# The order of the layers in a TensorE slot: second layer first

**Trace summary.** How to read it: one execution, slowest core, us unless ns; L and a number is a source line. 1 busy time by engine, 2 the same in 40 slices (tenths; PEclk the granted TensorE clock), 3 DMA queues, 4 the chain that set the end, 5 groups by cost and what they waited for, 6 DMA issues and landing times.

```text
span 766.9 us, 10572 instructions
## 1 busy us (share of the span) xinstructions
PE 728.8 (95%) x4340; PEld 642.9 (84%) x4340; DVE 361.2 (47%) x539; ACT 320.0 (42%) x498; POOL 72.4 (9%) x36
## 2 busy tenths in 40 slices
PE   1499999999999999999999999999999999999996
PEld 0288889999999999999888888888888888888884
DVE  5988677897877963447523122121221212122123
ACT  8795556876686665347232112221113211111110
POOL 0000000000000000000043000430106401011010
PEclk9999999999999999999999999999999999999998
DMA  9920110111120000014060033000230000000211
GB/s 285 277 63 1 42 33 31 42 25 39 43 63 1 1 21 2 1 43 124 1 194 15 0 96 94 4 15 1 75 103 15 14 1 15 0 15 1 55 42 44
DMA packets 41259, 37.12 MB, mean 48 GB/s; under 512 B 2567, under 2 KB 39670, under 8 KB 41206
## 3 DMA queue, kind: packets, MB, share of 16 engines
q1 hardware_dynamic: 41206, 36.39, 15.7%
HBM read 33.98 MB, written 2.38 MB: 47 GB/s over the span
## 4 chain that ended last, share of the span: by engine, by line
PE 92%; ACT 2%; DVE 2%; issue 1%; DMA 1%; SPq 0%; DVEq 0%; ACTq 0%
PE h_bank L1222 12%; PE h_bank L1224 12%; PE h_bank L1223 12%; PE o_s L1273 6%; PE o_s L1282 6%; PE o_s L1276 6%; PE x_bank L1282 4%; PE x_bank L1276 4%; PE x_bank L1273 4%; PE o_s L1234 3%; PE x_bank L1114 3%; PE x_bank L1120 2%; PE x_bank L1167 2%; PE h_bank L1219 2%; PE x_bank L1159 2%; PE x_bank L1184 1%
## 5 line engine op out<-in xcount | busy, mean ns | idle before, releaser
L1064 DVE SCALAR_TENSOR_TENSOR gel<-h_bank,geh 128x512 fp32r<-128x512 f32 x96 | 66.5, 693 | 294.1 <-ACT geh L836 294.1
L1222 PE MATMUL h_bank<-xh,wl 128*128 128x512 f32 (+1 forms) x528 | 186.4, 353 | 0.0
L836 ACT ACTIVATE geh<-h_bank 128x512 fp32r<-128x512 f32 x96 | 57.5, 599 | 301.4 <-PE x_bank L1282 157.5
L1224 PE MATMUL h_bank<-xh,wh 128*128 128x512 f32 (+1 forms) x528 | 179.9, 341 | 0.0
L1223 PE MATMUL h_bank<-xl,wh 128*128 128x512 f32 (+1 forms) x528 | 179.9, 341 | 0.0
L1222 PEld LDWEIGHTS h_bank<-xh,wl 128*128 128x128 f32 x528 | 99.9, 189 | 12.3
L1223 PEld LDWEIGHTS h_bank<-xl,wh 128*128 128x128 f32 x528 | 99.9, 189 | 12.2
L1224 PEld LDWEIGHTS h_bank<-xh,wh 128*128 128x128 f32 x528 | 99.7, 189 | 11.3
L681 POOL TENSOR_TENSOR wl<-w_raw,wh 128x768 fp32r<-128x768 f32 x24 | 44.1, 1841 | 515.3 <-ACT wh L808 515.2
L812 ACT ACTIVATE sp<-sp 128x512 f32<-128x512 f32 x48 | 30.3, 632 | 58.3 <-DVE sp L1000 58.3
L1000 DVE TENSOR_SCALAR sp<-h_bank 128x512 uint32<-128x512 uint32 x48 | 33.1, 689 | 31.2 <-PE h_bank L1224 29.6
(11 more groups left out here) (203 smaller groups left out, 1150.7 us busy)
## 6 DMA issues: line engine op xcount, KB each, us to landing
w_raw<-weights SPq DMA_DIRECT2D x96, 192.0 KB, 3.5
share<-shares SPq DMA_DIRECT2D x12, 256.0 KB, 3.4
b_v<-v_rows SPq DMA_DIRECT2D x5, 384.0 KB, 3.2
b_ai<-im_rows SPq DMA_DIRECT2D x4, 384.0 KB, 3.8
b_ar<-re_rows SPq DMA_DIRECT2D x4, 384.0 KB, 3.3
b_k<-k_rows SPq DMA_DIRECT2D x4, 384.0 KB, 3.3
b_q<-q_rows SPq DMA_DIRECT2D x4, 384.0 KB, 4.1
out_t<-acc SPq DMA_DIRECT2D x8, 192.0 KB, 2.5
```

The lines of the kernel that those rows point to most:

```text
L836: act.activation(geh[:, g % NG, :], tile_bank(g), ACT.Relu).then_inc(ge_hi, 1)
L1064: dve.scalar_tensor_tensor(gel[:, g % NG, :], tile_bank(g), 0.0, geh[:, g % NG, :].bitcast(F32), ALU.max, ALU.subtract).then_inc(ge_lo, 1)
L1222: pe.matmul(dst, w_l[:, k, :], xh[:, k, cols], start=k == 0, stop=False)
L1224: mm = pe.matmul(dst, w_h[:, k, :], xh[:, k, cols], start=False, stop=k == KC - 1)
```

**Old kernel.**

- time, median of 3 (us): 768.41 (767.77 to 770.22)
- profiled execution (us): 768.64, span 766.9
- TensorE matmul busy: 728.8 us, 95%
- TensorE weight load busy: 642.9 us, 84%
- VectorE busy: 361.2 us, 47%
- ScalarE busy: 320.0 us, 42%
- GpSimd busy: 72.4 us, 9%
- mean granted TensorE clock: 0.997

**Reference program.**

```python
def _attn_ref(q, k, v, a_re, a_im):          # 2 batches, 8 heads, 768 steps, head size 48
    for t in range(S):                       # a complex decaying state
        S_re, S_im = ar*S_re - ai*S_im + kv, ar*S_im + ai*S_re
        y[:, :, t] = einsum('bhd,bhde->bhe', q[:, :, t], S_re)

def _moe_ref(x, w_in, w_out):                # 1536 tokens, 384 -> 2048 -> 384
    h = x @ w_in
    g = maximum(h, 0) + log1p(exp(-abs(h)))  # softplus
    return g @ w_out

def _moe2_ref(x, domain_probs, w1, w2):      # 4 experts, 384 -> 1024 -> 384
    p = domain_probs / (domain_probs.sum(-1, keepdims=True) + 1e-09)
    for e in range(E):
        out += p[:, e:e+1] * (maximum(x @ w1[e], 0) @ w2[e])
```

**Patch.** In every slot but five TensorE's order was first layer of tile g, second layer of tile g-4, attention's products. It becomes second layer of tile g-4, first layer of tile g, attention's products. In the slots in which a pair's accumulation banks are turned over (20, 36, 52, 68, 84) the order stays first layer, attention, second layer. The other engines' programs are not touched.

```diff
             for g in range(-LEADS[0], TILES):
+                turn_of_pair = SF < g < S_TILES and g % SF == LAG
+                if g >= LAG and not turn_of_pair:
+                    outputs(g - LAG)
                 if g >= 0:
                     hidden(g)
-                if SF < g < S_TILES and g % SF == LAG:
-                    for p, s in stages_at(g):
-                        attention(p, s)
+                for p, s in stages_at(g):
+                    attention(p, s)
+                if turn_of_pair:
                     outputs(g - LAG)
-                else:
-                    if g >= LAG:
-                        outputs(g - LAG)
-                    for p, s in stages_at(g):
-                        attention(p, s)
```

**After the run.** New time over old: 1.0327, so slower.

| | before | after |
|---|---|---|
| time, median (us) | 769.02 (767.77 to 770.22) | 794.10 (793.40 to 795.05) |
| ratio to before | | 1.0327 (95% interval 1.0314 to 1.0340) |
| span of the profiled execution (us) | 766.9 | 791.9 |
| TensorE matmul busy (us) | 728.8 | 736.8 |
| mean granted TensorE clock | 0.997 | 0.998 |

The kernel is slower by 25.1 us, 3.3%; the forecast was 788 us, 777 to 799. The clock and the work of the other engines did not move (VectorE is busy for 361.4 us against 361.2, ScalarE for 319.1 against 320.0).

What follows compares the result with a forecast made beforehand. TensorE, busy for all 300.00 us in 450 to 750 us, was taken to bound the kernel, so every new wait adds in full: 768.4 + 9.7 (experts) + 10 (softplus layers) = 788 us, range 777 to 799.

Steps and rivals of the forecast that it cites:

- That nothing could be won: Wherever the change acts: TensorE has no waits there, so reordering the same matmuls wins nothing; faster 0.02, same 0.05, slower 0.93.
- The experts' bank reads: Expert blocks, slot f=3: six matmuls (1.36 us) instead of 15 cover VectorE's bank read; short by 0.9 us, 11 blocks, +9.7 us.
- The low part in the softplus network: Odd softplus slots: TensorE needs the low part, queued behind the sign step, too early; mean 0.25 us times 40, +10 us.
- the way to the other side: Whole kernel: block waits are covered and VectorE keeps up in odd slots, so nothing is exposed; 768 us, same 0.05.
- the forecast's own chain: Odd softplus slots: VectorE's sign step and low part end about 1.5 us after the first layer; six matmuls take 0.7 us.

**Why the prediction was right.**

**The main cause.** Taking the second layer first leaves TensorE's work as it was and shortens the time between a first layer and the next hand-over that waits on it: the second-layer matmuls that used to cover the other engines' work on the new tile have already been done. TensorE had no idle time in these stages (300.00 of 300.00 us busy before, 294.13 after), so nothing absorbs a shortfall, and the time went from 769.0 to 794.1 us. This is shown from both sides. With TensorE's new order kept and only VectorE's order changed, so that the low part of the activation and the reads of the output banks no longer queue behind work that waits for the newest first layer, the kernel took 775.8 us; the same edits under the old order took 769.2. With VectorE untouched and TensorE's old order put back in 51 of 183 slots, it took 769.2 us as well, with the other 132 in the new order.

**That nothing could be won** held: the matmuls are the same and TensorE had no idle time to fill. The 132 slots that cost nothing gained nothing either.

**The experts' bank reads.** The forecast set a chain of 2.25 us (ScalarE's Relu, VectorE's low part, VectorE's first bank read) against six matmuls, 1.36 us, that cover it. That makes TensorE 0.9 us late at 11 ends of blocks, 9.7 us. There are 11 waits. At one of them the pause is 0.81 us longer than the normal spacing of matmuls (458.53 - 457.49 - 0.23), a little less than forecast; the profile lists 0.65 of it as idle time. The slower restart told of below adds about 0.13, which makes 0.94 us. With the reads moved ahead alone the kernel took 783.7 us, 10.4 less, which is 11 x 0.94. The step was right. Its sum is 0.7 us small because the restart was left out; the shortfall itself was put slightly too high.

**The low part in the softplus network.** The forecast was 0.25 us on average over 40 odd slots, 10 us. Moving the low part ahead of the sign step alone took 8.9 us off; by the trace the 13 waits cost about 10.7 us (6.9 listed, and 0.29 more for each, see below). The size came out, but its distribution was wrong, and that it came out was luck. It was read from five slots between 240 and 280 us, where attention's products fill the slots; two of the five were said to be short by 0.6 us. After the change TensorE waits in one of these two, at 250.58 us, with a pause 0.50 us longer than normal (0.34 listed, and 0.16 that counts as busy). In the other one VectorE had been behind before the change: its sign step began 1.28 us after the slot's last first-layer matmul (251.15 to 252.43). After the change it begins 0.68 us behind it (255.46 to 256.14), and the low part is in time. That VectorE would keep up in this way was part of what the forecast had named as the way to the other side. In the four pairs whose slots have attention only 5 waits came, of about 0.3 us each. The other 8, of about 0.66 us, stand after 330 us, where no attention is left to cover anything. There the forecast's own chain fits: 1.5 us for VectorE against 0.7 us of matmuls is short by 0.8, and the pauses are 0.82 (0.66 and 0.16). An overestimate in the full slots and an oversight of the bare ones cancelled. Slots of all kinds should have been read, the emptiest first.

**What the sum left out: ScalarE's hand-overs.** The forecast looked only at what VectorE hands over. The copy of attention's result y before the last transposes waits 4 times (1.9 us), because in ScalarE's queue it stands behind work that the newest first layer releases. The wait on the copy of the accumulation banks grew from 0.5 to 1.6 us. Its 1.1 us more is the nine second-layer matmuls (9 x 0.12 us) that left the time between the first layer of the slot before and this one; the slot of the wait itself was not changed. Listed waits and restarts together come to about 4.2 us (1.9 + 1.1 + 4 x 0.29). Taken from the runs the term is larger: 25.1 - 10.4 - 8.9 = 5.8 us when each VectorE move is measured by itself, and 6.8 us are still missing with both, because the removal of the waits on the low part brings up another wait on ScalarE (next paragraph). Either way it is most of the distance between 788 and 794. That these microseconds hang on ScalarE's copies is read from the waits and from two runs: with the old order back in the even softplus slots and at the ends of the expert blocks the waits on ScalarE stay and the kernel took 775.9 us, with it back in the odd softplus slots and at the same block ends they go and it took 769.2. That is as far as it is shown: ScalarE's own order was not changed in any run.

**A wait that hid another.** With all but one of the waits on the low part gone, by VectorE's order or by the even slots put back, three waits of 0.3 to 0.4 us on ScalarE's copy `kt` for attention's scores came up. The traces show where they come from. ScalarE works without a pause in the 7 us ahead of this copy (197.14 to 204.17 in the kernel after), so the copy keeps its time, while TensorE comes 0.5 us sooner, since its wait on the low part some 10 us earlier is gone. With the change alone the last matmul ahead of the scores is issued 0.61 us after the start of the copy (204.17 to 204.78), with the low part moved ahead 0.08 us after it (203.16 to 203.24); the copy takes 0.57 us in both. So a part of what the removed waits cost was not to be had back by that move.

**Reading the time.** The list of waits showed 17.2 us of new idle time and the kernel lost 25. The Trainium skill ("Perfetto Trace Analysis", section on the Tensor Engine instruction) says that a matmul's start in a trace is the start of its operand fetch and that its end is estimated from the size of the instruction. The trace agrees: every matmul of 512 columns is given 0.39 us while they start 0.23 us apart, so the first 0.16 us of every hole count as busy. For the 28 new holes (13 + 11 + 4) that is 4.5 us of the 8.0 us by which TensorE's busy time grew. The rest, about 0.13 us for each hole, is the slower restart; both together are the 0.29 us (8.0 / 28) that a new wait cost beyond what the list gives it.

**What to carry to other kernels.**

On an engine without idle time a reordering can only lose, unless it removes a wait: list each hand-over between engines, what lies over it now and what would lie over it then, and look first at the slots with the least other work. Count what stands ahead of the handed-over result in the producer's queue, since an operation whose inputs are ready is still held by one ahead of it that waits for the newest tile. A hand-over can lose its cover in a slot that is not edited, and a wait that is removed can bring up a later one that it had hidden. If the order is wanted, moving the ready operation ahead in the producer's queue gets back most of the time (18.3 of 25.1 us here).

**What the runs showed of the hardware.**

After a pause TensorE comes back slowly here. At the end of an expert block its matmuls start at 457.49, 458.53, 458.86, 459.09: the pause is 1.04 us where 0.23 is normal, and the next interval is 0.33 us. The hole costs 0.81 + 0.10 us and some hundredths after that, 0.94 in all, where the list of waits has 0.65. In all the windows shown the granted clock stayed at 1.00, the upper of its two levels (2.4 GHz), across these holes, of which the longest wait was 1.6 us.

For the normal spacing the Trainium skill ("TensorE: Matmul & The Clock Gate", section "Back-to-back issue gap") gives N/2.4 + 2.5 ns for isolated matmuls, which would be 216 ns at 512 columns, and about 131 ns as a sustained figure. These 32-bit matmuls, each with its own weight load, start 226 ns apart (300 us over 1325): near the first figure and far from the second.
